# Batch 0 attended in two rounds of passes, score biases loaded by DMA, and the last query blocks of two heads in one tile

### What does this kernel compute?

```python
# B, H, S, D = 4, 8, 576, 64; d_model 512, d_ff 1024, d_tok 256, d_ch 1536
cum = np.cumsum(np.maximum(s, 0.0), axis=-1)
bias = -(cum[:, :, :, None] - cum[:, :, None, :])
scores = np.where(causal, -1e9, q @ k.T * D ** -0.5 + np.minimum(bias, 0.0))
attn = np.exp(scores - max); attn = attn / (sum(attn) + 1e-9)
x = heads_joined(attn @ v)                                  # (B, S, 512)
x_prev = x shifted by one position
xk = mu_k * x + (1 - mu_k) * x_prev;  xr = mu_r * x + (1 - mu_r) * x_prev
x = sigmoid(xr @ w_r) * (np.maximum(xk @ w_k, 0) ** 2 @ w_v)
u = x + (np.maximum(x.T @ w_tok1, 0) @ w_tok2).T
out = u + np.maximum(u @ w_ch1, 0) @ w_ch2
```

### Which lines change?

Batch 0 is attended in eight passes: A for query blocks 0 to 2 of each of its four pairs, B for blocks 3 and 4; the other pairs are one pass F each. The dense turns start at slot 22, with B passes and the first pairs of batch 1 between the first turn's products. Keys are transposed for A and again for B. DVE and GpSimd make one row of cumulative differences for each query block and head, which goes to DRAM; a DMA loads it into the score tile on all partitions, and GpSimd only masks the diagonal. The last query blocks of the two heads share a tile of 128 rows (one in rows 0 to 63, the other in 64 to 127, zeros elsewhere in the queries). Stores of gated outputs are issued by ScalarE, and GpSimd splits the values in one instruction a part.

```diff
-GATE_AT = 34
-FIRST_PAIRS, TURN_PAIRS = [0, 7, 14, 21], [-6, 4]
-PAIR_AT = FIRST_PAIRS + [GATE_AT + turn * TURN_SLOTS + at for turn in range(STEPS - 2) for at in TURN_PAIRS]
+CHUNKS = {"A": (0,), "B": (1,), "F": (0, 1)}
+PASSES = ([(p, "A") for p in range(CT)] + [(p, "B") for p in range(CT)] + [(p, "F") for p in range(CT, PAIRS)])
...
+GATE_AT = 22
+A_AT, B_AT = [0, 3, 7, 13], [17, 21, 24, 28]
+LATE_AT = [GATE_AT + at for at in (10, 16, 23, 30)]
+TURN_PAIRS = [-6, 4]
+PASS_AT = A_AT + B_AT + LATE_AT + [GATE_AT + turn * TURN_SLOTS + at for turn in range(2, STEPS - 2) for at in TURN_PAIRS]
...
-FIRST_MIX = [10, 16, 19, 19, 24, 26, 34, 36]
-MIX_IN_TURN = [14, 14, 16, 17, 17, 19, 20, 20]
+FIRST_MIX = [10, 11, 13, 13, 16, 18, 19, 20]
+MIX_IN_TURN = [14, 14, 15, 17, 17, 19, 20, 20]
...
-SPLIT_SLOTS = [8, 11, 15, 17, 18, 23, 24, 25, 26, 29, 30, 31, 32, 34, 35, 36]
+SPLIT_SLOTS = [10, 12, 16, 17, 18, 20, 21, 22, 23, 25, 26, 27, 28, 29, 30, 31]
...
+            def load_z(n, i):
+                pair = PASSES[n][0]
+                for bank, nth in Z_HELD[n, i].items():
+                    sp.wait_ge(t_filled[bank], nth)
+                if i < LAST_BLK:
+                    rows_of = cum_dram[pair * 2:pair * 2 + 2, Z_AT[i]:Z_AT[i + 1]]
+                    sp.dma_start(z_heads(n, i), rows_of.unsqueeze(0).to_broadcast([P, 2, AT[i + 1]]))\
+                        .then_inc(z_in[z_turn(n)][i], 16)
+                    return
+                for h in range(2):
+                    row = cum_dram[pair * 2 + h:pair * 2 + h + 1, Z_AT[i]:Z_AT[i + 1]]
+                    sp.dma_start(z_view(n, i, 0)[LAST_ROWS[h]], row.to_broadcast([REST, S]))\
+                        .then_inc(z_in[z_turn(n)][i], 16)
...
+            def bias(n, i):
+
+                pool.wait_ge(z_in[z_turn(n)][i], Z_LOADS[n, i])
+                if i < LAST_BLK:
+                    diag = z_heads(n, i, AT[i])
+                    nc.gpsimd.affine_select(out=diag, in_=diag, compare_op=ALU.is_ge, fill=masked, base=0,
+                                            pattern=[[0, 2], [-1, P]], channel_multiplier=1).then_inc(bias_ready, 1)
+                    return
+                diag = z_view(n, i, 0, AT[i])
+                nc.gpsimd.tensor_tensor(diag, diag, later[:], ALU.add).then_inc(bias_ready, 1)
...
+                if piece == "s4":
+                    for t in range(2):
+                        for m, (a, b) in enumerate(((0, 0), (1, 0), (0, 1))):
+                            done = nc.tensor.matmul(s_bank[t][:, 0:HALF], q_part(n, a, LAST_BLK),
+                                                    k_part(n, b, t * HALF, (t + 1) * HALF), start=m == 0, stop=m == 2)
+                        done.then_inc(s_filled[t], 1)
+                    return
...
+                for h in heads if i < LAST_BLK else (0,):
+                    for k in range(first, end):
+                        c0 = AT[k] if k < LAST_BLK else S - P
+                        done = nc.tensor.transpose(t_bank[bank][:, at:at + P], z_view(n, i, h, c0, c0 + P), ident[:])
+                        at += P
...
+            def store_gated(step, c):
+                if step < STEPS - 2:
+                    act.wait_ge(m_read_dve, reach(step, CT, c + 1))
+                    nc.scalar.dma_start(mixed_v[step, c, :, :], gate[:, c, :]).then_inc(stored, 16)
...
-            dve.wait_ge(cum_t, 1)
-            full = (NBLK - 1) * 2 * PAIRS
-            nc.vector.tensor_copy(cum_q[:, 0:NBLK - 1, :].rearrange("p i h -> p (i h)"), o_bank[0][:, 0:full])
-            nc.vector.tensor_copy(cum_q[0:REST, NBLK - 1, :], o_bank[0][0:REST, full:full + 2 * PAIRS])\
-                .then_inc(cum_q_ready, 1)
+            dve.wait_ge(cum_ready, 1)
+            for i in range(*PARTS[0]):
+                nc.vector.tensor_scalar(cum_rel[:, Z_AT[i]:Z_AT[i + 1]], cum[:, 0:AT[i + 1]], -1.0,
+                                        cum[:, AT[i]:AT[i] + 1], ALU.mult, ALU.add).then_inc(rel_made, 1)
```

More of the change, by code:

```diff
@@ L94 @@
[L94 to L101, removed]
+PE_AT = [("q", 0, 0, 0, 0), ("s4", None, 2, 4, 4), ("vA", 5, None, 6, 6), ("k", 0, 1, 0, 0), ("w3", None, 3, 6, 6),
+         ("w2", 4, None, 5, 5), ("s2", 2, None, 2, 2), ("w1", 3, None, 4, 4), ("s1", 0, None, 1, 1),
+         ("s3", None, 1, 3, 3), ("gate",), ("nA", 5, None, 6, 6), ("vB", None, 5, 8, 8), ("w4", None, 4, 7, 7),
+         ("nB", None, 5, 8, 8)]
@@ L104, in pieces @@
+TABLES = {"PE": PE_AT, "ACT": ACT_AT, "DVE": DVE_AT, "POOL": POOL_AT}
+assert all(PASS_AT[-1] + at[3] < TWO_LEFT for table in (ACT_AT, DVE_AT) for _, *at in table if at)
 def pieces(table, slot):
@@ L107, in pieces @@
             yield None, piece
[L108 to L114, removed]
+            continue
+        for n, (_, kind) in enumerate(PASSES):
+            if slot - PASS_AT[n] == at[2 if kind == "F" and n < EARLY else "AB.F".index(kind)]:
+                yield n, piece
+Q_USES = {"A": [("q0", 0)], "B": [("q1", 1)], "F": [("q0", 0), ("q1", 1)]}
@@ L137 @@
[L137 to L141, removed]
+        for n, piece in pieces(TABLES[engine], slot):
+            if n is None:
+                continue
+            for sem, what in made(n, piece):
+                seen[sem] = seen.get(sem, 0) + 1
+                nth[sem, n, what] = seen[sem]
+    return nth, seen
+S_BLOCKS = {"s1": (0, 1), "s2": (2,), "s3": (3,), "s4": (4,)}
@@ new lines, with part_of, pe_makes, act_makes @@
+E_BLOCKS = {"e1": (0, 1), "e2": (2,), "e3": (3,), "e5": (4,)}
+LAST_ROWS = [slice(h * REST, (h + 1) * REST) for h in range(2)]
+def part_of(piece):
+    return "AB".index(piece[1])
+def pe_makes(n, piece):
+    yield from ((f"t{bank}", name) for name, bank in t_uses(n, piece))
+    yield from ((f"split{bank}", name) for name, bank in t_uses(n, piece) if name[0] != "n")
+    if piece in S_BLOCKS:
+        yield "s", piece
+    if piece in ("vA", "vB"):
+        yield "pv", part_of(piece)
+def act_makes(n, piece):
+    for i in E_BLOCKS.get(piece, ()):
+        for h in range(2 if i < LAST_BLK else 1):
+            yield "exp", (i, h)
+    if piece in ("oA", "oB"):
+        yield "o", part_of(piece)
@@ new lines, in dve_makes, with pool_makes @@
+def dve_makes(n, piece):
+    for i in S_BLOCKS.get(piece, ()):
+        yield "read", i
+    if piece in ("rA", "rB"):
+        yield "inv", part_of(piece)
+    if piece in ("oA", "oB"):
+        yield "added", part_of(piece)
+    yield from ((f"t{bank}", name) for name, bank in t_uses(n, {"mA": "nA", "mB": "nB"}.get(piece, piece)))
+def pool_makes(n, piece):
+    if piece[0] == "b":
+        yield "bias", int(piece[1])
+    if piece == "vh":
+        yield "vh", 0
+    if piece == "vl":
+        yield "vl", 0
+    if piece in ("xA", "xB"):
+        yield "spread", part_of(piece)
@@ new lines @@
+(PE_NTH, PE_TOTAL), (ACT_NTH, ACT_TOTAL), (DVE_NTH, DVE_TOTAL), (POOL_NTH, POOL_TOTAL) = (
+    count(engine, made) for engine, made in
+    (("PE", pe_makes), ("ACT", act_makes), ("DVE", dve_makes), ("POOL", pool_makes)))
+assert all(DVE_NTH[key] == at for key, at in PE_NTH.items() if key[0] in ("t0", "t1"))
+assert all(ACT_NTH["o", n, part] == DVE_NTH["added", n, part] == PE_NTH["pv", n, part] for n, part in
+           ((n, part) for n, (_, kind) in enumerate(PASSES) for part in CHUNKS[kind]))
@@ new lines, in t_nth, with split_nth, last_block, last_scores @@
+def t_nth(n, name):
+    return PE_NTH[f"t{T_BANK[name]}", n, name]
+def split_nth(n, name):
+    return PE_NTH[f"split{T_BANK[name]}", n, name]
+def last_block(n):
+    return BLOCKS_OF[PASSES[n][1]][-1]
+def last_scores(n):
+    return max(PE_NTH["s", m, piece] for m in range(n + 1) for piece in S_BLOCKS if ("s", m, piece) in PE_NTH)
+def turn_of(n):
+    return n if n < CT else 0
+def loads(n, per_kind):
+    return 16 * sum(per_kind[kind] for m, (_, kind) in enumerate(PASSES[:n + 1]) if turn_of(m) == turn_of(n))
@@ new lines, with z_turn @@
+Q_LOADS, K_LOADS, V_LOADS = ([loads(n, per_kind) for n in range(len(PASSES))] for per_kind in
+                             ({"A": 2, "B": 4, "F": 4}, {"A": 2, "B": 2, "F": 2}, {"A": 2, "B": 3, "F": 3}))
+def z_turn(n):
+    return n if n < CT else n % 2
+Z_LOADS = {(n, i): 16 * sum(1 if i < LAST_BLK else 2 for m in range(n + 1)
+                            if z_turn(m) == z_turn(n) and i in BLOCKS_OF[PASSES[m][1]])
+           for n, (_, kind) in enumerate(PASSES) for i in BLOCKS_OF[kind]}
+SPREADS = [(n, name) for n, (_, kind) in enumerate(PASSES) for name in ("nA", "nB") if part_of(name) in CHUNKS[kind]]
@@ new lines @@
+S_ORDER = sorted((nth, n, piece) for (sem, n, piece), nth in PE_NTH.items() if sem == "s")
+S_BEFORE = {(n, piece): max(DVE_NTH["read", m, i] for i in S_BLOCKS[old])
+            for (_, m, old), (_, n, piece) in zip(S_ORDER, S_ORDER[1:])}
+FIRST_SCORES = {"A": "s1", "B": "s3", "F": "s1"}
+SCORES_NEED = {(n, FIRST_SCORES[kind]): [name for name, _ in Q_USES[kind]] + ["k0", "k1"]
+               for n, (_, kind) in enumerate(PASSES)}
```

(224 more changed lines are left out.)

440 lines of the change are left out of this document (209 added, 231 removed), and 3 rows, old and new, of the table DVE_AT.

### Where does the old version spend its time?

One profiled execution on the slowest core, in us unless ns is written; L12 is line 12 of the kernel. 1 busy time (PEld: TensorE's weight loads), 2 busy tenths in 40 slices (PEclk: granted clock), 3 DMA queues, 4 the chain that ended last, 5 costly groups with the idle time before them and its releaser, 6 DMA issues.

```text
span 920.5 us, 16464 instructions
## 1 busy us (share of the span) xinstructions
PE 875.0 (95%) x5797; PEld 769.7 (84%) x5797; DVE 515.2 (56%) x1193; ACT 377.8 (41%) x950; POOL 396.7 (43%) x684
## 2 busy tenths in 40 slices
PE   5876889999999999999999999999999999999998
PEld 4665678888899988998899997888888888888898
DVE  3667577878878788788766754124322422242232
ACT  2575576557565675656634442121111112111111
POOL 4575888766967769677755615400000000000000
PEclk9997799999999999999999999999999999999999
DMA  4661212141131320413013114100110020010010
GB/s 103 196 182 39 64 42 52 28 104 40 45 100 27 86 58 20 98 46 87 1 46 154 46 53 163 51 1 1 46 52 1 23 75 1 1 47 1 1 46 24
DMA packets 79968, 51.74 MB, mean 56 GB/s; under 512 B 60240, under 2 KB 69072, under 8 KB 79888
## 3 DMA queue, kind: packets, MB, share of 16 engines
q1 hardware_dynamic: 79888, 50.70, 19.0%
HBM read 41.17 MB, written 9.51 MB: 55 GB/s over the span
## 4 chain that ended last, share of the span: by engine, by line
PE 76%; issue 7%; POOL 7%; DVE 5%; ACT 4%; DMA 1%; SPq 1%; DVEq 0%; POOLq 0%; ACTq 0%
PE psum L174 57%; PE psum L782 6%; PE psum L738 4%; PE psum L753 3%; POOL sq L661 2%; ACT z L970 2%; POOL v_hl L584 1%; PE psum L719 1%; DVE p_t L1174 1%; DVE z L1156 1%; POOL z L598 1%; PE psum L763 1%; POOL k_lo L665 1%; PE psum L849 1%; PE psum L836 1%
## 5 line engine op out<-in xcount | busy, mean ns | idle before, releaser
L1314 DVE SCALAR_TENSOR_TENSOR hid_lo<-psum,hid_hi 128x512 fp32r<-128x512 f32 (+1 forms) x60 | 38.3, 638 | 154.5 <-ACT hid_hi L1081 154.5
L1081 ACT ACTIVATE hid_hi<-psum 128x512 fp32r<-128x512 f32 (+1 forms) x60 | 33.3, 555 | 201.5 <-PE psum L174 201.5
L598 POOL TENSOR_SCALAR z<-cum_k,cum_qp 128x128 f32<-128x128 f32 (+4 forms) x160 | 92.5, 587 | 47.5 <-DMA cum_k<-cum_scratch 34.7
L970 ACT ACTIVATE z<-z,z_min 128x128 f32<-128x128 f32 (+4 forms) x160 | 95.0, 596 | 36.2 <-DVE z_min L1156 36.0
L174 PE MATMUL psum<-u_hi,c_hi 128*128 128x512 f32 (+1 forms) x240 | 90.3, 376 | 0.0
L174 PE MATMUL psum<-hid_hi,c_hi 128*128 128x512 f32 (+1 forms) x240 | 90.0, 375 | 0.0
L174 PE MATMUL psum<-hid_hi,c_lo 128*128 128x512 f32 (+1 forms) x240 | 88.6, 369 | 0.0
L174 PE MATMUL psum<-u_hi,c_lo 128*128 128x512 f32 (+1 forms) x240 | 88.6, 369 | 0.0
L174 PE MATMUL psum<-hid_lo,c_hi 128*128 128x512 f32 (+1 forms) x240 | 88.6, 369 | 0.0
L174 PE MATMUL psum<-u_lo,c_hi 128*128 128x512 f32 (+1 forms) x240 | 88.6, 369 | 0.0
L1156 DVE CUSTOM_DVE_ANT_0 z<-psum,z 128x128 f32<-128x128 f32 (+4 forms) x160 | 70.5, 478 | 24.8 <-PE psum L738 18.1
(11 more groups left out here) (131 smaller groups left out, 2171.9 us busy)
## 6 DMA issues: line engine op xcount, KB each, us to landing
cum_k<-cum_scratch SPq DMA_DIRECT2D x32, 288.0 KB, 3.6
q_raw<-in_q SPq DMA_DIRECT2D x32, 144.0 KB, 2.6
k_raw<-in_k SPq DMA_DIRECT2D x32, 144.0 KB, 3.0
mixed_scratch<-gate SPq DMA_DIRECT2D x32, 144.0 KB, 1.8
x_t<-mixed_scratch SPq DMA_DIRECT2D x8, 576.0 KB, 4.6
out<-o_sb SPq DMA_DIRECT2D x18, 256.0 KB, 2.0
v_raw<-in_v SPq DMA_DIRECT2D x32, 128.0 KB, 2.3
c_raw<-in_moe_w_ch SPq DMA_DIRECT2D x4, 768.0 KB, 6.5
```

Of the source, the lines that this page charges most:

```text
L598: done = nc.gpsimd.tensor_scalar(z_view(h, i), cum_k[0:r, h, 0:n], -1.0, cum_qp[0:r, i, h:h + 1], ALU.mult, ALU.add)
L970: nc.scalar.activation(w, w, ACT.Exp, bias=z_min[0:SIZE[i], h, i:i + 1], scale=-1.0, accum_out=z_sum[0:SIZE[i], p % 2, i, h:h + 1]).then_i ...
L1081: nc.scalar.activation(hid[f % 3][0][:, 0, 0:WIDTH[j]], s_bank[f % 2][:, 0:WIDTH[j]], ACT.Relu)\
L1314: nc.vector.scalar_tensor_tensor(lo, s_bank[f % 2][:, 0:WIDTH[j]], 0.0, hi.bitcast(F32), ALU.max, ALU.subtract).then_inc(hid_lo, 1)
```

### How long did it take before?

| what | value |
|---|---|
| median of the runs | 924.64 us |
| profiled execution, span | 920.5 us |
| TensorE busy | 875.0 us (95%) |
| DVE, ScalarE, GpSimd busy | 515.2, 377.8, 396.7 us |
| GpSimd, bias tiles (L598), 160 of 587 ns | 92.5 us |
| DMA moved | 51.74 MB, mean 56 GB/s |

### What was predicted before the run?

From the first dense product on, TensorE was taken to set the time. The sum was 924.6 - 22 (head) - 4 (shared tile) + 6 (waits) = 905 us, with 888 to 921 in 8 of 10 cases.

### What happened to the run time?

New time over old: 1.0272, so slower.

The changed kernel takes 950.05 us (median of four runs, 946.35 to 954.21) against 925.0 us (median of four runs of the kernel before): 1.0272 times the time before, 95% interval 1.0234 to 1.0311. It is slower by 25 us; faster by 20 was forecast. Its profiled execution spans 946.5 us, against 920.5.

A forecast was written before the change was run, and what follows sets the result against it.

The forecast's parts named there:

- the limit from the first dense product on: Dense turns: TensorE sets the time, busy through 200 to 220 us at full clock; work taken off other engines brings nothing.
- the 38 us of attention still owed: Between dense products: 34 us of TensorE work left from the head, plus 4 us for keys transposed twice.
- 6 us were set against the gain: First two turns: 6 us lost to waits in the crowded turns and for bias loads that wait for their tile.
- The 22 us that the head was to gain: Head: 68 + 38 = 106 us for what took 128.6 us before, so 22 us gained.
- The first dense product was put at 68 us: Head: dense work starts near 68 us instead of 128.6, with 35 us of TensorE work done by then.
- Four passes at half the spacing of a whole pair: Head: four first rounds, paced by DVE and ScalarE chains, at about half of 21.4 us each, behind a start at 13 us.
- The small terms: Weight transposes: the shared tile gains 4 us in all; GpSimd's lighter load is off the path after the head.
- the 4 us forecast: Weight transposes: the shared tile drops 5 of 30 a pair, the rest are wider; 0.3 us a pair, 4 us in all.
- The strongest way to the other side: First turn: clock falls to 0.67 or lower, biases late, 22 us lost, about 932 us; slower had chance 0.08 overall.

### Why was the prediction wrong?

**The main cause.** The kernel lost 25 us (950.05 against 925.0), and the tighter slot tables are the main cause that the runs show. These tables say in which slot each piece of an attention pass is issued; the new ones put TensorE pieces of one pass that depend on each other through ScalarE and DVE side by side, with no dense product between. With batch 0 attended in one round, the new tables took 957.2 us and the old ones 929.2 with otherwise the same kernel but for one mix slot: 28 us. In the kernel with one round and the old tables, keys moved into the slot of their queries, as the sole difference, cost 18 us (929.2 to 947.3 us). In the changed kernel itself the old spacing in just the last seven passes gave back 7.6 us (950.05 to 942.49). The rest of its loss, the 17 us by which turn 2 starts late (266 us against 249), is put down to the same tables by analogy with the one-round kernels, where the new tables start turn 2 at 277 us and the old ones at 252; in the changed kernel it was not isolated.

**The mechanism.** After the last query transpose, ScalarE rounds the high half (0.77 us for two) and DVE subtracts it (0.89 us for two) before the keys may have the banks; TensorE stood idle for 1.04 us. The dense matmuls of that slot, which show no wait of their own, start at 278.26 us, behind the keys: the waiting transposes held up the dense work that the table puts behind them. The Trainium skill, "TensorE: Matmul & The Clock Gate", section "Step-by-step: what each phase is for", states that matmuls stay in program order. The trace agrees: the dense work at 278.26 us follows the 1.04 us of idle time and does not fill it.

**The step that failed.** The forecast took TensorE, busy for 20 of 20 us in a dense turn of the kernel before, as the limit from the first dense product on. So it priced the 38 us of attention still owed there at TensorE's own speed, and put nothing for TensorE's waits in the later turns (6 us were set against the gain, for waits in the first two turns and for late bias loads). That fullness belonged to the old order of pieces. The changed kernel was 18.2 us busy in 300 to 320 us at the full clock, with 14.8 us of waits in turns 2 to 5 where 2.9 had been; turns 2 to 5 took 240 us instead of 230. The offsets were in the full diff and were not priced: in the turns, queries and keys went from slots 0 and 1 to 0 and 0. The 22 us that the head was to gain failed with it, as the next paragraph says.

**The first round was mis-sized.** The first dense product was put at 68 us; it came at 95.3, 27 us later. Four passes at half the spacing of a whole pair were too short: each pass still goes from queries to keys, scores, exponentials, weights and values through three engines. TensorE's waits added up to 37.5 us in 0 to 94 us, against 33.1 us in 0 to 128 us before. The work then owed ran badly as well: turns 0 and 1 took 171 us for passes and dense products together, where the forecast leaves some 159 (from 68 us to 22 us ahead of the 249 of the kernel before). So turn 2 started 17 us late and not 22 us early: 27 us of the difference arose before the first dense product and 12 behind it.

**The rounds.** With the tight tables, attending batch 0 in one round did not help: 957.2 against 950.05 us, with turn 2 at 277 us instead of 266. That run had a wait of 10.1 us in its head that the changed kernel lacks, ScalarE's for the load of a gate weight, so whether the two rounds gain or lose a few us is not shown. Two rounds with the old spacing all through were not run; whether they beat 925 us stays open.

**The small terms.** The shared tile did cut the weight transposes' busy time, 60.7 to 56.9 us, close to the 4 us forecast. Together with the biases by DMA it brought no gain: with one round and the old tables put back, the kernel took 1.0055 times the time before. In that run ScalarE waits 10.9 us for the gate weight's load, issued at 37.3 us instead of 27, and TensorE 11.2 us in consequence, so it doesn't tell whether the data path would gain without that. TensorE in turns 2 to 5 waits 10.9 us instead of 2.9, mostly ahead of weight transposes; which part of the new data path makes these waits was not isolated. GpSimd's busy time fell from 396.7 to 290.2 us in the changed kernel, and no gain from it shows.

**The strongest way to the other side** was named as a clock that falls while the first turn is under way and biases that come late, 932 us. The first half came true in part: the granted clock was 0.74 in 80 to 100 us, 0.91 in 100 to 120 and 0.83 in 140 to 160, where the dense turns of the kernel before ran at 1.00. Three times the filler neither held it at 1.0 nor changed the time (951.5 us). The four runs of the changed kernel were granted 0.981, 0.977, 0.971 and 0.967 on average and took 946.35, 948.31, 951.79 and 954.21 us, so 0.014 of clock goes with 7.9 us. Thirteen runs of the kernel before were granted 0.983 to 0.992, 0.986 on average, against 0.974. By that slope I estimate that some 6 to 7 us of the 25 go with the lower clock; whether the clock costs them, or the holes in TensorE's work cost both, is not shown. Turns 2 to 4 lost 10 us at the full clock, and no clock explains that.

### What carries over to other kernels?

A full TensorE row shows that the order of issue was good, and not that the engine sets the time whatever is issued: when a diff moves offsets in a schedule, look for each pair of pieces tied through another engine and count what is left between them. Price an uncovered neighbourhood by the trace's own round trip, here 1.0 us of idle and 1.5 us of time per pass. Look at such a table as a whole, since one piece moved alone here carried its wait to the next neighbour. And when a part of a change is put back alone, see whether the rebuilt kernel has waits that neither of the two has: here a load behind others in its queue cost ScalarE 10 us in the head.

### What did the hardware show that was not expected?

Keys moved next to their queries made the span 19.7 us longer, but only 13.5 us of it stood as waits of those transposes; TensorE's busy time grew by 6.3 us for the same instructions. The granted clock, 0.981 over 945.1 us against 0.985 over 925.4, accounts for some 4 us of that by my estimate (18.0 against 13.9 us short of the full clock); for the rest no run gives a cause. So the price of a hole is read from the measured time and not from the wait alone.

Three times the filler transposes before the dense work raised the granted clock from 0.74 to 0.87 in 80 to 100 us, and in 100 to 120 us it fell to 0.70, where it was 0.91 with fewer: the clock was moved about rather than held.
